# Attention, dense layer and routed experts on one core: the second part of each expert's tokens without a switch in the first eight tiles

**Trace summary.** How to read it: one execution, slowest core, us unless ns; L and a number is a source line. 1 busy time by engine, 2 the same in 40 slices (tenths; PEclk the granted TensorE clock), 3 DMA queues, 4 the chain that set the end, 5 groups by cost and what they waited for, 6 DMA issues and landing times.

```text
span 686.8 us, 13695 instructions
## 1 busy us (share of the span) xinstructions
PE 647.2 (94%) x4787; PEld 539.3 (79%) x4792; DVE 363.7 (53%) x1331; ACT 351.1 (51%) x1010; POOL 160.2 (23%) x210
## 2 busy tenths in 40 slices
PE   8899999999999999999999999999989689888964
PEld 4578888888888889989899889898876466667753
DVE  3867865555455534334344253344777266677661
ACT  4877866655655533333323333334554266666661
POOL 3456511231223102001001010010031536443421
PEclk9999999999999999999999999999999989998999
DMA  6657834323421271200201102002232728776650
GB/s 211 187 173 235 258 113 168 96 88 104 140 76 41 80 235 60 93 1 11 83 1 51 41 0 92 0 0 94 91 109 99 218 77 276 253 241 226 229 190 14
DMA packets 45285, 81.61 MB, mean 119 GB/s; under 512 B 6720, under 2 KB 10816, under 8 KB 45216
## 3 DMA queue, kind: packets, MB, share of 16 engines
q1 hardware_dynamic: 41232, 75.01, 33.2%
q0 software_dynamic: 3440, 4.67, 2.4%
q10 hardware_dynamic: 544, 1.05, 0.4%
HBM read 64.54 MB, written 16.94 MB: 119 GB/s over the span
## 4 chain that ended last, share of the span: by engine, by line
PE 66%; issue 11%; DVE 9%; DMA 7%; POOL 3%; ACT 2%; SPq 0%; POOLq 0%; DVEq 0%
PE ph L1562 24%; PE px L1575 24%; DMA more_raw<-we 4%; DVE w_lo L1130 4%; PE pe_h L1675 3%; PE pscore L1512 3%; PE ptrans L1521 3%; PE pctx L1534 2%; PE py L1695 2%; PE px L1788 1%; POOL slot_table L766 1%; POOL probs L758 1%; DMA w_raw<-we 1%; PE ph L1586 1%; DMA slot_table<-slot_row,slot_i 1%
## 5 line engine op out<-in xcount | busy, mean ns | idle before, releaser
L1562 PE MATMUL ph<-x_hi,w_hi 128*128 128x256 f32 x576 | 165.9, 288 | 0.4 <-DVE x_lo L1191 0.4
L1562 PE MATMUL ph<-x_lo,w_hi 128*128 128x256 f32 x576 | 160.4, 278 | 0.0
L1562 PE MATMUL ph<-x_hi,w_lo 128*128 128x256 f32 x576 | 160.2, 278 | 0.0
L1288 DVE SCALAR_TENSOR_TENSOR gated<-gated,ph 128x256 f32<-128x256 f32 x144 | 60.5, 420 | 181.4 <-ACT gated L1007 181.4
L1575 PE MATMUL px<-w_hi,g_hi 128*128 128x512 f32 x288 | 117.8, 409 | 1.0 <-DVE g_lo L1297 1.0
L1562 PEld LDWEIGHTS ph<-x_hi,w_hi 128*128 128x128 f32 x576 | 108.2, 188 | 7.6 <-issue 3.3
L1575 PE MATMUL px<-w_hi,g_lo 128*128 128x512 f32 x288 | 113.6, 394 | 0.0
L1575 PE MATMUL px<-w_lo,g_hi 128*128 128x512 f32 x288 | 113.0, 392 | 0.0
L1562 PEld LDWEIGHTS ph<-x_lo,w_hi 128*128 128x128 f32 x576 | 108.7, 189 | 3.7
L1562 PEld LDWEIGHTS ph<-x_hi,w_lo 128*128 128x128 f32 x576 | 108.6, 188 | 0.0
L1007 ACT ACTIVATE gated<-ph 128x256 f32<-128x256 f32 x144 | 54.9, 381 | 94.3 <-PE ph L1562 94.3
(11 more groups left out here) (232 smaller groups left out, 977.0 us busy)
## 6 DMA issues: line engine op xcount, KB each, us to landing
more_raw<-we SPq DMA_DIRECT2D x84, 256.0 KB, 7.1
w_raw<-wf SPq DMA_DIRECT2D x32, 256.0 KB, 4.5
w_raw<-we SPq DMA_DIRECT2D x28, 256.0 KB, 4.3
vs<-vw SPq DMA_DIRECT2D x16, 384.0 KB, 3.3
qs<-qT SPq DMA_DIRECT2D x16, 288.0 KB, 3.8
ks<-kT SPq DMA_DIRECT2D x16, 288.0 KB, 4.4
xT_dram<-x_stage SPq DMA_DIRECT2D x16, 288.0 KB, 3.1
x_lo<-xT_dram SPq DMA_DIRECT2D x8, 512.0 KB, 3.9
```

The source lines that it names most:

```text
L1288: nc.vector.scalar_tensor_tensor(gated[s % 2][:, :], gated[s % 2][:, :], 1.0, ph[s % 2][:, 0:TT], ALU.add, ALU.mult).then_inc(gated_done, 1)
L1562: last = nc.tensor.matmul(ph[f % 2][:, 0:TT], up_w(w, k, f), x[p][:, k, :], start=(at == 0 and n == 0), stop=(at == KD - 1 and n == 2))
```

**Timings so far.**

| | before |
|---|---|
| time, median of 3 runs | 686.01 us (684.76 to 687.24) |
| the profiled execution: its time, its span | 688.44 us, 686.8 us |
| TensorE busy in the span | 647.2 us (94%) |
| VectorE, ScalarE busy | 363.7 us (53%), 351.1 us (51%) |
| granted TensorE clock, mean | 0.985 |

**Reference program.**

```python
x  = attention(q, k, v)                      # (4, 8, 576, 64) -> (2304, 512)
h  = x @ w_in;  x = (h * sigmoid(1.702 * h)) @ w_out        # 512 -> 2048 -> 512
xc = x[x @ w_skip > 0]
e  = argmax(xc @ w_gate);  g = softmax(xc @ w_gate)[e]
for e in range(8):                            # w1: 512 x 1024, w2: 1024 x 512
    y[e_idx == e] = g * (relu(xc[e_idx == e] @ w1[e]) @ w2[e])
out[computed] = xc + y
```

**Patch.** The first eight tiles always multiply the second part, with no branch and no flag; only the loop's tiles keep the switch. In those tiles the second part's first product moves ahead of the first half of the main up product, the transpose of the next second part (`next_rest`) moves from the middle of a tile's first up product into the last quarter of the down product of the tile before, and the second tile has an order of its own. ScalarE and VectorE take their splits in another order to match. The order of the last dense tile's tail and of the first expert tile is changed too.

```diff
-FILL = 16
+FILL = 32
+        SECOND_STEPS = [s for s in range(GF + 1, FB) if s not in (LOGIT_STEP, RANK_STEP - 1)]
+        SECOND_CH = len(SECOND_STEPS)
         def second_chunk(s):
-            return [s - GF - 1] if s > GF else []
-        SECOND_CH = FB - GF - 1
+            return [SECOND_STEPS.index(s)] if s in SECOND_STEPS else []
...
 # ScalarE, a tile
-                for ch in late[:1]:
-                    expert_hi(t, p, ch)
-                copy_xe_rest(t, p)
-                for ch in late[1:]:
-                    expert_hi(t, p, ch)
-                relu(t, 0)
-                relu_of_rest(t)
+                if is_second(t):
+                    relu_of_rest(t)
+                else:
+                    for ch in LATE:
+                        expert_hi(t, p, ch)
+                    relu_of_rest(t)
+                    relu(t, 0)
                 copy_hT_rest(t)
+                next_hi(0, 1, 2)
                 relu(t, 1)
-                next_hi(0)
                 split_h_hi(t, 0)
-                next_hi(1, 2, 3, 4)
+                next_hi(3, 4, 5)
                 split_h_hi(t, 1)
-                next_hi(5, 6, 7, 8)
+                next_hi(6, 7, 8, 9)
                 if more:
                     xe_split_hi(t + 1, 1 - p)
-                next_hi(*range(9, LATE[0]))
+                    copy_xe_rest(t + 1, 1 - p)
+                next_hi(*range(10, LATE[0]))
...
 # VectorE, a tile
-                next_lo(0)
+                next_lo(0, 1, 2)
                 split_h_lo(t, 0)
-                next_lo(1, 2)
-                if not second:
+                next_lo(3, 4)
+                if not is_second(t):
                     rest_rows(t, s, p)
-                next_lo(3, 4)
+                next_lo(5)
                 split_h_lo(t, 1)
-                if second:
+                next_lo(6, 7)
+                if is_second(t):
                     rest_rows(0, 0, 0)
-                next_lo(5, 6, 7)
-                if second:
                     rest_rows(t, s, p)
+                next_lo(8, 9)
                 if more:
                     xe_split_lo(t + 1, 1 - p)
-                next_lo(8, 9, 10, 11)
                 main_rows()
-                next_lo(*range(12, LATE[0]))
+                next_lo(*range(10, LATE[0]))
...
 # TensorE
             def over_tile(t, p):
-                rest_up(t, p)
-                e_up(t, p, 1, range(KD // 2))
-                transpose_h_rest(t)
+                if is_second(t):
+                    e_up(t, p, 1, range(KD // 2))
+                    rest_up(t, p)
+                else:
+                    rest_up(t, p)
+                    e_up(t, p, 0)
+                    transpose_h_rest(t)
+                    e_up(t, p, 1, range(KD // 2))
                 e_up(t, p, 1, range(KD // 2, KD))
+                if is_second(t):
+                    transpose_h_rest(t)
                 transpose_h(t, 0)
                 rest_down(t, p)
...
-            e_down(0, 0, 0, 1, range(FPO - 1))
+            e_down(0, 0, 0, 1, range(FPO - 2))
             pe.wait_ge(gathered_rest[0], 16)
-            pe.wait_ge(rest_cleared, 1)
             transpose_rest(0)
+            e_down(0, 0, 0, 1, range(FPO - 2, FPO - 1))
+            rest_up(0, 0)
+            next_main(1, 1, 0)
             e_down(0, 0, 0, 1, range(FPO - 1, FPO))
+            transpose_h_rest(0)
+            next_rest(1, 1, 0)
+            rest_down(0, 0)
+            e_up(1, 1, 0)
...
             def routed_tile(s, p, t, more=True):
                 if is_first(t):
-                    first_rest_part(p)
                     return
-                over = over_of(t)
-                e_up(t, p, 0, range(KD // 2))
-                next_rest(t, p, s)
-                e_up(t, p, 0, range(KD // 2, KD))
-                with pe.If(over > 0):
+                if isinstance(t, int):
                     over_tile(t, p)
-                with pe.Else():
-                    main_tile(t, p)
+                else:
+                    over = over_of(t)
+                    with pe.If(over > 0):
+                        over_tile(t, p)
+                    with pe.Else():
+                        main_tile(t, p)
                 e_down(t, p, s + p, 0, range(FPO // 2))
                 transpose_h(t, 1)
                 e_down(t, p, s + p, 0, range(FPO // 2, FPO))
                 e_down(t, p, s + p, 1, range(FPO // 2))
                 if more:
                     next_main(t + 1, 1 - p, s + p)
+                    next_rest(t + 1, 1 - p, s + p)
                 e_down(t, p, s + p, 1, range(FPO // 2, FPO))
```

More of the change, by code:

```diff
@@ L229, in program @@
         second_slot = sb("second_slot", [P, TJ])
-        over_f = sb("over_f", [1, E])
-        over_i = sb("over_i", [1, E], I32)
         ov_counts = sb("ov_counts", [1, E])
@@ L406, in program @@
         meta_chain = sem("meta_chain")
-        rest_cleared = sem("rest_cleared")
         gather_slots_in = sems("gather_slots_in", 2)
         first_slots_in = sem("first_slots_in")
-        over_done = sem("over_done")
         second_slot_done = sem("second_slot_done")
@@ L505, in is_first, with is_second @@
             return isinstance(t, int) and t == 0
+        def is_second(t):
+            return isinstance(t, int) and t == 1
         def rank_step(t):
@@ L1063, in _ @@
             all_tiles(act, tile)
+            copy_x2(NT - 1)
             xe_split_hi(0, 0)
-            copy_x2(NT - 1)
+            act.wait_ge(x2_transposed, NT * 2 * TJ - TJ)
+            nc.scalar.activation(x2T[:, 0, :, :], ph[0][:, :].rearrange("p (k t) -> p k t", t=P), ACT.Copy).then_inc(x2T_copied, TJ)
             act.wait_ge(x2_copied_a, NT)
@@ L1069, in _ @@
                 act.dma_start(dst[N - TT:N, :].rearrange("(j p) d -> p j d", p=P), x2[:, :, :]).then_inc(last_x2_stored, 16)
-            act.wait_ge(x2_transposed, NT * 2 * TJ - TJ)
-            nc.scalar.activation(x2T[:, 0, :, :], ph[0][:, :].rearrange("p (k t) -> p k t", t=P), ACT.Copy).then_inc(x2T_copied, TJ)
+            copy_parts(NT - 1, px2[1])
+            relu(0, 0)
             expert_hi(0, 0, EARLY_CH)
-            relu(0, 0)
-            copy_parts(NT - 1, px2[1])
             expert_hi(0, 0, EARLY_CH + 1)
@@ L1081, in _ @@
             split_h_hi(0, 1)
-            for ch in range(SECOND_CH, ECH - 2):
+            for ch in range(SECOND_CH, ECH - 3):
                 second_hi(ch)
@@ L1091, in routed_tile @@
                 if is_first(t):
-                    relu_of_rest(t)
-                    xe_split_hi(t + 1, 1 - p)
-                    copy_hT_rest(t)
-                    second_hi(ECH - 2)
+                    relu_of_rest(0)
+                    copy_hT_rest(0)
+                    xe_split_hi(1, 1)
+                    copy_xe_rest(1, 1)
+                    second_hi(LATE[0])
                     act.wait_ge(rest_down_done, 1)
                     nc.scalar.activation(first_rest[:, :], py_rest, ACT.Copy).then_inc(first_rest_done, 1)
-                    second_hi(ECH - 1)
+                    relu(1, 0)
+                    for ch in LATE[1:]:
+                        second_hi(ch)
                     return
-                late = [] if isinstance(t, int) and t == 1 else list(LATE)
-                for ch in late[:1]:
-                    expert_hi(t, p, ch)
-                copy_xe_rest(t, p)
-                for ch in late[1:]:
-                    expert_hi(t, p, ch)
-                relu(t, 0)
-                relu_of_rest(t)
+                if is_second(t):
[5 more added lines that the diff above has]
+                    relu(t, 0)
                 copy_hT_rest(t)
+                next_hi(0, 1, 2)
                 relu(t, 1)
-                next_hi(0)
                 split_h_hi(t, 0)
-                next_hi(1, 2, 3, 4)
+                next_hi(3, 4, 5)
                 split_h_hi(t, 1)
-                next_hi(5, 6, 7, 8)
+                next_hi(6, 7, 8, 9)
                 if more:
                     xe_split_hi(t + 1, 1 - p)
-                next_hi(*range(9, LATE[0]))
+                    copy_xe_rest(t + 1, 1 - p)
+                next_hi(*range(10, LATE[0]))
             def tiles_known():
@@ L1368, in _ @@
             slots_out(NT - 1, prank_in(px2[1]))
[L1369 to L1373, removed]
             dve.wait_ge(list_done, 1)
@@ L1380, in _ @@
             last.then_inc(in_late_done, 1)
-            dve.wait_ge(meta_chain, 2)
-            nc.vector.tensor_copy(over_i[:, :], over_f[:, :]).then_inc(over_done, 1)
+            expert_lo(0, 0, EARLY_CH + 1)
             split_h_lo(0, 1)
@@ L1389, in _ @@
             expert_lo(0, 0, EARLY_CH + 3)
[L1390 to L1395, removed]
+            dve.wait_ge(slots_done, NT)
+            nc.vector.tensor_tensor(counts[:, 0:E], slot_base[0:1, :], expert_base[0:1, :], ALU.subtract).then_inc(meta_chain, 1)
+            dve.wait_ge(meta_chain, 1)
+            for ch in range(SECOND_CH, ECH - 3):
+                second_lo(ch)
```

(79 more changed lines are left out.)

**Predicted.** The prediction took the chain through weight loads, splits and the down product as the bound, TensorE near full where second parts are done; 0 + 1 - 5 + 0.5 = -3.5 us from 686.0 gave 682.5 us, range 676 to 689 us.

**Effect.** About level: a run takes 0.43% less time than it did.

| | before | after |
|---|---|---|
| time, median of 20 runs each, taken in turn | 689.46 us (684.76 to 693.60) | 687.15 us (683.92 to 691.14) |
| ratio, 95% interval | | 0.9957 (0.9936 to 0.9978) |
| the profiled execution: its time, its span | 688.44 us, 686.8 us | 688.22 us, 686.6 us |
| TensorE busy | 647.2 us (94%) | 658.4 us (96%) |

The kernel is faster by 0.43% by the ratio, about 3 us; the two medians differ by 2.3 us. The first three runs of the kernel before, on which the prediction stood, had a median of 686.01 us, 3.45 us under that of its 20. The two profiled executions differ by 0.2 us alone: that of before lies 1.0 us under its median, that of after 1.1 us above. So the two traces are read for where time went within the span, and the ratio for how much was won.

A forecast was written before the change was run, and what follows sets the result against it.

The forecast's parts named there:

- the second tile's own balance: Second tile: +2.4 us from multiplying its second part without the branch, less about 2.5 us for clock and earlier work: about 0.
- the new wait for the gather, with the clock behind it: Second tile: TensorE wants the third tile's gathered second part before the down product's last part; exposed part 1 us net.
- third to seventh tiles: Second part's first product goes first, releasing the next expert's first eight slots earlier: 20.0 to 19.0 us a tile, -5 us.
- the last tile: Eighth expert tile: it skips less than it pays, +0.5 us.
- a third: Third to seventh tiles: share of the about 3.4 us earlier slot release expected to count on the chain.
- net of what the tile gains elsewhere: Second tile: the gather wait's exposed part was put at 1 us after offsetting the tile's other gains.
- The branch costs 3.77 and 2.00 us, and these go: Second tile: the branch skipping the second part costs waits of 3.77 and 2.00 us, 5.8 us, which go.

**Why the prediction was wrong: near in its sum, wrong in its terms.**

The forecast was -3.5 us from 686.0 us, 682.5 us. Measured were 0.43% or 3.0 us by the ratio, from 689.46 to 687.15 us by the medians. Of the 4.65 us between the two times, 3.45 us lie in the time before, whose three first runs were low; the forecast time lay 7.0 us under the median of 20 runs, and 2.3 us of that came. The sum came near by luck: all four terms had other sizes, and they offset each other.

| term of the sum, us | forecast | traces |
|---|---|---|
| the second tile's own balance | 0 | -2.6 |
| the new wait for the gather, with the clock behind it | +1 | +6.2 |
| third to seventh tiles | -5 | -6.3 |
| the last tile | +0.5 | +2.5 |

The traces' terms add up to -0.2 us, not to -3: the traced execution of before was 1.0 us faster than its median, that of after 1.1 us slower. Where in the kernel these 2.1 us lie isn't shown. So the outcome in the traces is two nearly equal amounts, 6.3 us won by an earlier release of weight slots and 6.2 us lost at one wait, beside two smaller ones that also offset each other.

**The main cause of the gain is the earlier release of the weight slots.** The forecast said that the second part's first product, put ahead of the first up product, frees the next expert's first eight slots earlier, and gave it 5 us over five tiles. The mechanism held: the third to seventh tiles went from 100.1 to 93.9 us, 6.3 us less, although the sixth now multiplies a second part that it skipped before, and the waits of TensorE for `h_lo`, 5.8 us before, went. With that product and the transpose of its result put back behind the up product the kernel took 699.15 us, 12 us more than the changed one. With ScalarE's and VectorE's old split order under the early release it took 685.43 us, within the noise of the changed one. The forecast took "a third" of the 3.4 us by which the product moves, 1.0 us a tile; from the old to the new order each of the third to sixth tiles won 1.4 us. The other half of this finding wasn't foreseen: the new split order needs the early release. With three chunks split ahead of `h`, a late release costs the middle tiles 21.0 us each, against 19.6 us in the old order throughout with no switch.

**The gather wait, put at 1 us, was the step that failed.** The forecast named the wait and put its exposed part at 1 us "net of what the tile gains elsewhere". The gather of the third tile's second part follows, on GpSimd's queue, the output rows of the first tile's second part, and TensorE now asks for it in the second tile. It was exposed for 4.63 us, and behind it the granted clock was 0.50 (563.35 to 568.5 us), TensorE's lower level of 1.2 GHz, so that 16 matmuls took 1.94 us that took 1.07 us at the higher level. With those rows computed at the start of the second tile, ahead of eight weight splits, the kernel took 680.36 us (ratio 0.9880 to the kernel before, against 0.9957), and the way from the transposes ahead of the wait to the third tile's start took 2.0 us instead of 8.2 us: the wait cost 6.2 us in all, more than the whole measured gain. The error lay in netting it against gains elsewhere in place of asking when TensorE would arrive: at 558.7 us, with the gather landing at 563.3 us. The gains elsewhere in the second tile were there too, 2.6 us, and covered less than half of it.

**"The branch costs 3.77 and 2.00 us, and these go" mixed two things.** The wait of 3.77 us went with the branch: without the switch, in the old order, TensorE has none at that place. The one of 2.00 us was none of the branch's. With the second parts of the sixth and eighth tiles left out by the program's text, without any branch, waits of 1.63 and 1.51 us ahead of the down product stayed; they are the way of `h` through its transpose and split, which the second part's second product otherwise covers. A second part thus costs less net than its 4.1 us. And the second tile's own balance, called about 0, was a gain: with the switch alone taken out of the old order, the third tile started 2.3 us earlier, although the second tile did a second part of two terms (its products took 3.66 and 3.70 us in the changed kernel, 7.4 us together where 8.2 us were forecast, and the granted clock in 540 to 560 us was 0.83 before and 1.00 without the switch). Where the forecast had 0 + 1 us up to the third tile's start, the traces show +3.5 us: 2.6 us less for the second tile and the first together, and 6.2 us more for the gather wait.

**The last tile, put at +0.5 us, cost 2.5 us** (16.43 to 18.97 us from its first to its last matmul). It multiplies a second part that the kernel before skipped, and this part's first product ran right after a wait of 4.35 us, at a granted clock of 0.50 (660.2 to 663.7 us), in 3.57 us instead of 1.86 us. Leaving out the second parts of the sixth and eighth tiles won 5.5 us.

**Neither half of the change gains by itself.** The switch out of the old order: 694.14 us, ratio 1.0073. The new order with the switch in the third to eighth tiles: 692.16 us, ratio 1.0042. Both: 0.9957. Without the switch in the old order the waits for `h_lo` stay and the last tile is slow; with it in the new order TensorE stands for 9.6 us at the start of the eighth tile: 6.79 us behind two branches that follow on each other, for a further tile and for the second part, and 2.81 us inside the tiny matmul behind them. The switch's own price in six tiles, two of which skip, was 10.5 us with the same matmuls done (692.16 against 681.69 us). The Trainium skill, page "Runtime: NRT & Kernel Launch", section "Instruction fetch mechanics", says that a taken branch whose target lies outside the fetched window has to wait for a fetch by DMA. Part of the trace agrees: instruction packets moved during the waits of 3.77, 6.79 and 2.81 us. None moved during a wait of 1.81 us that also went with the switch and stands six matmuls into an up product. One moved, too, in 583 to 593 us of the kernel before, where TensorE had only 0.26 us of unnamed waits. The profile names no releaser, so the fetch as the cause of these waits isn't shown.

What stays open: the wait ahead of the eighth tile, 3.47 us before and 4.35 us after. The profile puts the second down to a weight split, but eight chunks of the eighth tile were split by then, and the branch for a further tile stands at that place in every kernel here; the count that it reads was written by 641.6 us. It wasn't tried without that branch. Open, too, is a wait of 2.55 us between the first two matmuls of the eighth tile in the old order without the switch, where no branch stands. The late release with the old split order wasn't run in otherwise the new kernel; that corner is read from the kernel before without its switch, which also differs in where the next second part is transposed.

**What to carry to other kernels.**

Where a small product holds the buffers that the next stage's loads wait for, put it first in its tile; here that won 6.3 us over five tiles, and the order of the other engines' splits made no difference beyond noise once it was done. When a transpose or product moves to an earlier place, write down when its input lands and when the engine will now arrive: a move that wins in the steady tiles can pay it all back once, at the first tile, where a short queue of other work stands ahead of its gather. A branch that skips cheap work is to be priced against the work by a run in which the work is left out without a branch: here the switch cost 10.5 us and the work of the two skipped parts 5.5 us.

**What the runs showed of the hardware.**

The same branch, taken to skip the second part, cost TensorE very different times: 3.77 us in the second tile of the kernel before, and no wait in its sixth and eighth tiles. With the switch in the new order 6.79 us stood behind two branches in a row. Where the second part was done, the wait of 0.26 us ahead of the down product isn't the branch's: it is there in the old order without the switch too. The Trainium skill, page "Advanced Engine Details and Errata", section "Control Flow Timing", has about 108 ns for a compare-and-branch; the wait of 3.77 us, which went with the branch, is 35 times that, so the instruction itself isn't what it consists of. The DMA queues of the kernel before during its 3.77 us wait (542.8 to 546.6 us): the 16 engines are full of weight loads, with one instruction packet among them.

```profile
q1 hardware_dynamic: 630, 1.14, 100.2%
q0 software_dynamic: 136, 0.01, 7.1%
q8 instruction: 1, 0.02, 2.4%
```

The clock's level behind a wait adds to the wait: the one of 4.63 us cost 6.2 us in all. In 660 to 680 us the granted clock was 0.74 in the kernel with the switch put back, behind its 9.6 us of waits, and 0.93 in that which left the same two parts out without a branch.
